# Linear attention and two expert layers: a ring of values of two units, middle values copied on GpSimd, another order of the query tiles

### Which function is being tuned?

```python
def phi(x):                                  # q, k, v: (4, 8, 576, 64)
    proj = np.einsum('bhsd,df->bhsf', x, w_phi)              # 128 features
    proj = proj - np.max(np.abs(proj), axis=-1, keepdims=True)
    return np.concatenate([np.exp(proj), np.exp(-proj)], axis=-1)
q_p, k_p = phi(q), phi(k)
kv = np.einsum('bhsf,bhsd->bhfd', k_p, v)
z = np.sum(k_p, axis=2)
num = np.einsum('bhsf,bhfd->bhsd', q_p, kv)
den = np.einsum('bhsf,bhf->bhs', q_p, z)[..., None] + 1e-06
x = num / den                                # to 2304 tokens of 512
# one of 8 experts (512 -> 1024 -> 512, relu) for each token, by the largest
# cosine of token and expert embedding, times its softmax weight
# then for all tokens: max(x @ w1, x @ w2, x @ w3) (768 wide) @ w_out
```

### Which lines change?

The values get a ring of two units (`VR`, 18 chunks) with six semaphores, and the loads are issued two thirds of a unit earlier, the keys one third. The four transfers per unit into `vm` are gone: `vm` has two buffers, and GpSimd writes them from `vs` with two `affine_select` that keep one half of the partitions and set the other to zero. The ring of exponentials has four buffers (`FR`) for keys and queries. On TensorE a step projects first, then turns the tile before it, then takes the numerators of the tile before that; the loop is one step longer. VectorE normalises and makes logits after the second `centre` of a step. At the start the matmul of the embeddings' squares comes before the first projection, and ScalarE's queue issues the embeddings before `w_phi`.

```diff
+    VR = 2
+    FR = 4
...
-                a("up_to_tiles", [P, 564])
-                vs = a("vs", [P, CH, 2 * VC])
-                vm = a("vm", [P, 2, 2, VC])
+                vs = a("vs", [P, VR * CH, 2 * VC])
+                vm = a("vm", [P, VR, 2, 2, VC])
...
-                kp = a("kp", [P, 3, 2, 4, FT])
+                kp = a("kp", [P, FR, 2, 4, FT])
...
             def load_v(i):
                 u, c3 = divmod(i, THIRDS)
-                if u:
-                    sp.wait_ge(kv_acc, summed_up((i - THIRDS + 1) * THIRD - 1))
-                chunks = slice(c3 * THIRD, (c3 + 1) * THIRD)
-                sp.dma_start(vs[:, chunks, 1:1 + 2 * HD], v[u, :, chunks].rearrange("p c h d -> p c (h d)")
-                             ).then_inc(v_in[c3], 16)
-                if c3 == 1:
-                    for b in range(2):
-                        rows = slice(b * HALF, (b + 1) * HALF)
-                        for h in range(2):
-                            sp.dma_start(vm[rows, h, b, 1 - h:1 - h + HD], v[u, rows, MID, h]).then_inc(vm_in, 16)
+                if u >= VR:
+                    sp.wait_ge(kv_acc, summed_up((i - VR * THIRDS + 1) * THIRD - 1))
+                at = u % VR * CH + c3 * THIRD
+                sp.dma_start(vs[:, at:at + THIRD, 1:1 + 2 * HD],
+                             v[u, :, c3 * THIRD:(c3 + 1) * THIRD].rearrange("p c h d -> p c (h d)")
+                             ).then_inc(v_in[i % (VR * THIRDS)], 16)
...
             load_v(0)
-            sp.wait_ge(ones_set, 2)
             load_v(1)
             load_k(3)
             sp.dma_start(taus[:, :], tau.partition_broadcast(P)).then_inc(tau_in, 16)
+            load_v(2)
+            load_k(4)
+            load_v(3)
             thirds = UNITS * THIRDS
             for i in range(thirds):
+                if i + 5 < thirds:
+                    load_k(i + 5)
                 if i + 4 < thirds:
-                    load_k(i + 4)
-                if i + 2 < thirds:
-                    load_v(i + 2)
+                    load_v(i + 4)
...
+            def middle(u):
+
+                chunk = u * CH + MID
+                pool.wait_ge(v_in[chunk // THIRD % (VR * THIRDS)], 16 * (u // VR + 1))
+                if u >= VR:
+                    pool.wait_ge(kv_acc, summed_up(chunk - VR * CH))
+                for b in range(2):
+                    values = vs[:, u % VR * CH + MID, :].rearrange("p (h c) -> p h c", h=2)
+                    one = nc.gpsimd.affine_select(out=vm[:, u % VR, :, b, :], in_=values, pattern=[[0, 2], [0, VC]],
+                                                  compare_op=ALU.is_ge, fill=0.0, base=(HALF - 1, -HALF)[b],
+                                                  channel_multiplier=(-1, 1)[b])
+                one.then_inc(vm_set, 1)
+
+            middle(0)
             constants()
-            for c in range(WC):
-                weight_low(0, c)
+            for m in range(KP + 1):
+                for u in range(1, UNITS):
+                    if m == (u * CH + MID) // BLOCKS - 1:
+                        middle(u)
+                c = m - A_HIGH // 2 - 1
+                if 0 <= c < WC:
+                    weight_low(0, c)
...
                     if c == MID:
-                        pe.wait_ge(vm_in, 64 * (u + 1))
+                        pe.wait_ge(vm_set, u + 1)
...
             keep_busy(7, one_f)
+            pe.wait_ge(emb_sq, 1)
+            nc.tensor.matmul(ke[:, 0:KD * 2 * E], one_f[:, :], esq[:, :], start=True, stop=True).then_inc(emb_sums, 1)
             pe.wait_ge(w_in, 16)
-            for m in range(KP + T + 1):
-                if m > KP:
+            pe.wait_ge(pads_set, 2)
+            for m in range(KP + T + 2):
+                if m < KP + T:
+                    project(m)
+                if m == KP + T:
+                    numerate(2 * (m - 2 - KP))
+                    numerate(2 * (m - 2 - KP) + 1)
+                if KP < m <= KP + T:
                     turn(2 * m - 2)
                     turn(2 * m - 1)
-                if m < KP + T:
-                    project(m)
-                if m == 0:
-                    pe.wait_ge(emb_sq, 1)
-                    nc.tensor.matmul(ke[:, 0:KD * 2 * E], one_f[:, :], esq[:, :], start=True, stop=True
-                                     ).then_inc(emb_sums, 1)
-                    pe.wait_ge(ones_set, 2)
+                if 1 <= m <= KP:
+                    accumulate(2 * m - 2)
+                    accumulate(2 * m - 1)
+                elif m >= KP + 2 and m != KP + T:
+                    numerate(2 * (m - 2 - KP))
+                    numerate(2 * (m - 2 - KP) + 1)
...
-                if 1 <= m <= KP:
-                    accumulate(2 * m - 2)
-                    accumulate(2 * m - 1)
-                elif m > KP:
-                    numerate(2 * (m - 1 - KP))
-                    numerate(2 * (m - 1 - KP) + 1)
...
+            act.dma_start(embd[:, :, :], emb_bd).then_inc(emb_in, 16)
             act.dma_start(wb[:, :], w_phi).then_inc(w_in, 16)
-            act.dma_start(embd[:, :, :], emb_bd).then_inc(emb_in, 16)
...
                 act.wait_ge(turned, n + 1)
-                if n >= 2:
-                    act.wait_ge(numerated, n - 1)
+                if n >= FR:
+                    act.wait_ge(numerated, n - FR + 1)
                 else:
-                    act.wait_ge(kv_acc, BLOCKS * (KSTEPS - 2 + n))
+                    act.wait_ge(kv_acc, BLOCKS * (KSTEPS - FR + 1 + n))
...
                 t = m - 2 - KP
-                if not odd and t >= 0:
-                    normalise(t)
                 if s < STEPS:
                     centre(s)
-                if not odd and t >= 0:
+                if odd and t >= 0:
+                    normalise(t)
                     dve.wait_ge(x_set, t + 1)
                     logits(t)
```

More of the change, by code:

```diff
@@ L84, in program @@
     UC = KD * 3 * P
+    assert KSTEPS % FR == 0
     assert HD == 64 and FT == P and CH == 9 and D == 512 and FF == 1024 and E == 8
@@ L267, in program @@
         k_in = [sem(f"k_in{i}") for i in range(KR)]
-        v_in = [sem(f"v_in{i}") for i in range(3)]
-        vm_in = sem("vm_in")
+        v_in = [sem(f"v_in{i}") for i in range(VR * THIRDS)]
+        vm_set = sem("vm_set")
         q_in = [sem(f"q_in{i}") for i in range(QR)]
@@ L418, in _ @@
             nc.gpsimd.memset(vs[:, :, 2 * VC - 1:2 * VC], 1.0).then_inc(pads_set, 1)
-            nc.gpsimd.memset(vm[:, :, :, :], 1.0)
             nc.gpsimd.memset(ident[:, :], 1.0).then_inc(pads_set, 1)
             pool.wait_ge(pads_set, 2)
[L422 to L426, removed]
             nc.gpsimd.affine_select(out=ident[:, :], in_=ident[:, :], pattern=[[-1, P]], compare_op=ALU.is_equal,
@@ L563, in accumulate @@
                     if c % THIRD == 0:
-                        pe.wait_ge(v_in[c // THIRD], 16 * (u + 1))
+                        pe.wait_ge(v_in[(u * CH + c) // THIRD % (VR * THIRDS)], 16 * (u // VR + 1))
                     if c == 0 and u >= 2:
@@ L567, in accumulate @@
                     if c == MID:
-                        pe.wait_ge(vm_in, 64 * (u + 1))
+                        pe.wait_ge(vm_set, u + 1)
                     for sg in range(2):
-                        features = kp[:, s % 3, sg, j, :]
+                        features = kp[:, s % FR, sg, j, :]
                         bank = kv[u % 2][h]
@@ L573, in accumulate @@
                             cols = slice(sg * 2 * VC, (sg + 1) * 2 * VC)
-                            values = vm[:, h].rearrange("p b c -> p (b c)")
+                            values = vm[:, u % VR, h].rearrange("p b c -> p (b c)")
                         else:
@@ L577, in accumulate @@
                             cols = slice((sg * 2 + b) * VC, (sg * 2 + b + 1) * VC)
-                            values = vs[:, c, h * VC:(h + 1) * VC]
+                            values = vs[:, u % VR * CH + c, h * VC:(h + 1) * VC]
                         for rows in SIDES:
@@ L628, in numerate @@
                         for b, rows in zip((first_b, second_b), SIDES):
-                            last = nc.tensor.matmul(nd[rows, h, cols], qp[:, n % 2, sg, j, rows],
+                            last = nc.tensor.matmul(nd[rows, h, cols], qp[:, n % FR, sg, j, rows],
                                                     kvs[:, g * KD + j, b, sg, h * VE:(h + 1) * VE],
@@ L879, in k_features @@
                 act.wait_ge(centred, s + 1)
-                if s >= 3:
-                    act.wait_ge(kv_acc, BLOCKS * (s - 2))
+                if s >= FR:
+                    act.wait_ge(kv_acc, BLOCKS * (s - FR + 1))
                 for sg in range(2):
-                    last = nc.scalar.activation(kp[:, s % 3, sg], cen[:, s % 2], ACT.Exp, scale=1.0 - 2 * sg)
+                    last = nc.scalar.activation(kp[:, s % FR, sg], cen[:, s % 2], ACT.Exp, scale=1.0 - 2 * sg)
                 last.then_inc(k_exp, 1)
@@ L887, in q_features @@
                 act.wait_ge(turned, n + 1)
```

(8 more changed lines are left out.)

### What does the profiler show before the change?

How to read it: one execution, slowest core, us unless ns; L and a number is a source line. 1 busy time by engine, 2 the same in 40 slices (tenths; PEclk the granted TensorE clock), 3 DMA queues, 4 the chain that set the end, 5 groups by cost and what they waited for, 6 DMA issues and landing times.

```text
span 806.2 us, 16892 instructions
## 1 busy us (share of the span) xinstructions
PE 780.7 (97%) x6536; PEld 697.8 (87%) x6536; DVE 351.3 (44%) x683; ACT 243.0 (30%) x483; POOL 261.9 (32%) x248
## 2 busy tenths in 40 slices
PE   8898999989999999999999999999999999999996
PEld 7788888777888888888888889989999999899994
DVE  5665788896445445435444453222302213122120
ACT  5676666643310244222222300111211111112111
POOL 1021124225884489644545970000010000100001
PEclk9999999999999999999999999999999999999999
DMA  4847364226771367133444311110011010100001
GB/s 131 256 123 238 103 189 130 80 68 207 230 229 51 140 238 259 60 118 132 136 174 155 144 58 31 63 40 27 17 50 27 26 39 13 52 0 13 27 1 39
DMA packets 54406, 82.93 MB, mean 103 GB/s; under 512 B 9088, under 2 KB 30720, under 8 KB 53568
## 3 DMA queue, kind: packets, MB, share of 16 engines
q1 hardware_dynamic: 39568, 39.09, 15.4%
q10 hardware_dynamic: 10752, 31.56, 10.9%
q0 software_dynamic: 4016, 11.29, 4.5%
HBM read 65.92 MB, written 16.01 MB: 102 GB/s over the span
## 4 chain that ended last, share of the span: by engine, by line
PE 88%; DVE 5%; DMA 3%; issue 2%; SPq 1%; ACT 0%; POOLq 0%; POOL 0%; DVEq 0%
PE up L808 9%; PE up L810 9%; PE up L809 9%; PE hp L750 6%; PE yp L777 6%; PE yp L775 6%; PE hp L752 6%; PE yp L776 6%; PE hp L751 6%; PE pj L554 4%; PE kv L580 4%; PE ht L760 3%; PE op L824 2%; PE op L826 2%; DVE mx L1060 2%; PE op L825 2%
## 5 line engine op out<-in xcount | busy, mean ns | idle before, releaser
L436 POOL TENSOR_TENSOR w<-raw,w 128x512 fp32r<-128x512 f32 x144 | 181.2, 1288 | 205.7 <-ACT w L928 205.7
L928 ACT CAST w<-raw 128x512 fp32r<-128x512 f32 x144 | 80.6, 619 | 187.7 <-DMA raw<-w 161.1
L522 POOL DMA_INDIRECT out<-os_,tag_s x18 | 17.5, 972 | 298.0 <-ACT os_ L1024 298.0
L808 PE MATMUL up<-yh,w 128*128 128x384 f32 x288 | 96.9, 336 | 0.0
L810 PE MATMUL up<-yh,w 128*128 128x384 f32 x288 | 96.4, 335 | 0.0
L809 PE MATMUL up<-yl,w 128*128 128x384 f32 x288 | 96.3, 334 | 0.0
L1391 DVE TENSOR_TENSOR m<-up,m 128x384 f32<-128x384 f32 x36 | 20.1, 557 | 174.1 <-PE up L810 174.1
L750 PE MATMUL hp<-w,xh 128*128 (+1 forms) x200 | 80.1, 401 | 1.3 <-DVE xl L1269 1.3
L1009 ACT COPY m<-up 128x384 f32<-128x384 f32 x36 | 17.2, 479 | 210.0 <-PE up L810 210.0
L775 PE MATMUL yp<-w,hh 128*128 (+1 forms) x200 | 80.5, 402 | 0.0
L777 PE MATMUL yp<-w,hh 128*128 (+1 forms) x200 | 78.5, 392 | 0.0
(11 more groups left out here) (212 smaller groups left out, 1444.0 us busy)
## 6 DMA issues: line engine op xcount, KB each, us to landing
raw<-w ACTq DMA_DIRECT2D x24, 1024.0 KB, 7.0
raw<-w SPq DMA_DIRECT2D x8, 1024.0 KB, 7.0
ys<-yo SPq DMA_DIRECT2D x25, 256.0 KB, 3.5
raw<-wx ACTq DMA_DIRECT2D x6, 1024.0 KB, 6.3
kr<-kx SPq DMA_DIRECT2D x24, 192.0 KB, 3.7
vs<-v SPq DMA_DIRECT2D x24, 192.0 KB, 3.8
qr<-qx SPq DMA_DIRECT2D x18, 256.0 KB, 4.0
xd<-xo SPq DMA_DIRECT2D x18, 256.0 KB, 2.9
```

The lines of the kernel that those rows point to most:

```text
L436: nc.gpsimd.tensor_tensor(half(m, LO)[:, cols], fetched(m)[:, cols], half(m, HI)[:, cols], ALU.subtract).then_inc(w_low, 1)
L808: nc.tensor.matmul(into, up_weight(HI, fm, k, j), yh[odd][:, k, :], start=k == 0, stop=False)
L928: nc.scalar.copy(half(n, HI)[:, cols], fetched(n)[:, cols]).then_inc(w_hi, 1)
```

### How fast was the old version?

| what | before |
| --- | --- |
| median of 3 runs (lowest, highest) | 809.35 us (808.14, 813.14) |
| the profiled execution: time, span | 808.0 us, 806.2 us |
| TensorE matmul, weight load | 780.7 us (97%), 697.8 us (87%) |
| VectorE, ScalarE, GpSimd busy | 351.3, 243.0, 261.9 us |
| TensorE busy, 0 to 15, 15 to 35, 35 to 60, 60 to 85 us | 12.21, 17.95, 23.11, 22.61 us |
| TensorE busy, 85 to 110, 110 to 130, 130 to 150 us | 24.31, 19.07, 18.39 us |
| VectorE busy, 110 to 130 us | 16.99 us |
| chain of waits: end of the projection at the stages' border, next turn | 83.12, 86.21 us |

### Did it help?

Run time went down by 1.6%.

The changed kernel takes 796.8 us (796.21 to 797.76, 3 runs) against 809.35 us; the ratio is 0.9842, with a 95% interval of 0.9806 to 0.9879. The profiled execution took 797.76 us, its span is 796.0 us. TensorE is busy for 776.5 us, 98% of it.

A forecast was written before the change was run, and what follows sets the result against it. The prediction took TensorE, busy for 97% of the span, to bound the kernel, so only its idle or slowly clocked time could be won: 809.35 - 5 - 1.5 - 1 - 3 + 1 = 799.9 us, predicted as 800.0 us, range 794 to 806.5 us.

The forecast's parts named there:

- The waits for loads: Key stage: TensorE stands still 4.6 us for values and 1.2 us for keys; 5 of these 5.8 us go.
- The clock: Key stage, behind its longest stall: granted clock of 0.93 over 25 us, 1.7 us to win, 1.5 us counted.
- The query stage: Query tiles: projecting first hides TensorE's wait for the last subtraction, 0.2 us on 16 tiles, 3 us.
- VectorE's 4.3 us per tile: Query stage: VectorE itself needs about 4.3 us per tile, against TensorE work of 4.44 us, so 0.2 us counted.
- The gap at the border of the stages: Between key and query stage, 83.1 to 86.2 us: projecting the first query tile ahead of the turns gives about 1 us.
- The start and the tail: Start waits for the embeddings' squares, last tiles' placing hides behind one numerator tile: together about 1 us lost.
- GpSimd's selects off the path: GpSimd's sixteen selects were said to lie off the path; no time was counted for them.
- The way to the other side: ScalarE and transfers limit the key stage, VectorE the query stage; later start and longer tail add 2 us: 811 us.

### Why was the prediction right in its direction and range, and where its terms missed?

The forecast was 800.0 us; the kernel took 796.8 us, 12.55 us less than before (809.35 us) and not 9.4. The main cause, that the key stage lost TensorE's waits for loads, was named. The terms were mis-sized both ways, and that their sum came so close is in part luck: the key stage gave 10.7 us where 6.5 were counted, the query stage 0.7 where 3 were counted, and a slow clock behind it took 1.9 us back that was not counted.

- **Main cause, shown by runs.** Before, values had room for one unit and were loaded about two thirds of a unit ahead, and the sync queue issued four small transfers per unit for the middle values (of the chunk that two batches share), which held it for 2.4 to 3.1 us, ahead of later loads. With both put back into the changed kernel it took 806.68 us against 796.8 us. With the ring of one unit alone it took 799.74 us, with the middle transfers alone 797.44 us. So 9.9 of the 12.55 us come from these two (8.6 by the ratios to the kernel before, run beside each), and either of the two cures alone gives most of it. Of the other 2.7 us, 1.5 are the order of the query tiles; the longer lead of the keys, the four buffers of exponentials and the new start were never put back alone.

| change put back or added | TensorE idle in the key stage | its last accumulation ends | time |
| --- | --- | --- | --- |
| none | 1.8 us | 74.4 us | 796.8 us |
| middle transfers | 2.1 us | 74.4 us | 797.44 us |
| ring of one unit | 5.1 us | 78.8 us | 799.74 us |
| ring of one unit, queue held 1.8 us per unit by six transfers of 16 bytes | 3.9 us | 77.8 us | 800.34 us |
| ring of one unit, queue held 2.7 us per unit by nine transfers of 12 bytes | 6.1 us | 81.0 us | 802.63 us |
| ring of one unit and middle transfers | 9.6 us | 83.7 us | 806.68 us |

- **The waits for loads, counted as 5 us, were too small.** The forecast added up two waits, 4.6 us for values and 1.2 us for keys, took 5 of the 5.8 as gone and left out 0.4 us for middle values. All are gone: TensorE's idle time in the stage was 8.1 us and fell to 1.8 us, 6.3 us less.
- **The clock, counted as 1.5 us, was more here and came back elsewhere.** Over the same key-stage matmuls the busy time fell from 72.72 to 67.96 us, 4.8 us, at a granted clock of 0.96 and then 1.00. With both load changes put back it was 69.4 us at 1.00, so some 3.3 of the 4.8 us go with the clock. The forecast had looked at 60 to 85 us alone; the projections of one step at 7.6 us took 1.97 us where those of others took 1.16. After, the clock was 0.89 in 146 to 161 us and 0.92 in 172 to 194 us. The mean of the whole span was 0.994 in both traces, so in this pair the clock is no net gain. That the waits had caused the low clock is not shown: with 9.6 us of idle time it was 1.00.
- **The query stage, counted as 3 us, gave 0.7: a step that failed.** It took 0.2 us from each of 16 tiles and set nothing against that at the two ends of the stage. Each stretch, by the starts of VectorE's normalisations (the last column has the old order of the query tiles put back into the changed kernel):

| stretch of the query stage | before | after | old order |
| --- | --- | --- | --- |
| last accumulation to the first normalisation | 5.96 us | 8.88 us | 5.96 us |
| first to seventeenth normalisation, 16 tiles | 78.55 us | 74.12 us | 78.57 us |
| from there to the end of the last numerators | 3.21 us | 3.99 us | 3.19 us |

The lines of these normalisations, two of before and two of after (timelines of VectorE):

```profile
91.08 0.77 DVE L1087 TENSOR_TENSOR xo<-nd,rec 128x584 f32<-128x584 f32 x1
169.63 0.77 DVE L1087 TENSOR_TENSOR xo<-nd,rec 128x584 f32<-128x584 f32 x1
```

```profile
83.28 0.77 DVE L1101 TENSOR_TENSOR xo<-nd,rec 128x584 f32<-128x584 f32 x1
157.40 0.77 DVE L1101 TENSOR_TENSOR xo<-nd,rec 128x584 f32<-128x584 f32 x1
```

The period of a tile fell by 4.43 / 16 = 0.28 us, more than counted. But TensorE now projects and turns one tile more before its first numerators, so the first normalisation comes 2.9 us later, and the end takes 0.8 us more. As the old order gives back all three stretches, they are the order's doing. With it the kernel took 798.27 us, so the order is worth 1.5 us in all.

The forecast also took VectorE's 4.3 us per tile as below TensorE's 4.44 us. VectorE also makes routes (the expert of each token) and places (its rank) for groups of tiles. From 105 us on the chain of waits runs through it: its tiles take 4.05 us (110.78 to 114.83) with neither, 5.27 us (105.51 to 110.78) with routes, on average (147.37 - 105.51) / 9 = 4.65 us. So VectorE, and no longer TensorE, sets the pace. Its waits for projections, 8.4 us in 90 to 160 us before, are gone; the only one left in 90 to 150 us after is for itself (waits of VectorE, before and after):

```profile
DVE mx L1060 <- PE pj L554: 8.4, 11, 0.9
```

```profile
DVE xo L1101 <- DVE rec L1092: 0.4, 1, 0.4
```

With the logits made twice on VectorE the kernel took 798.94 us, 2.1 us more, and in its trace VectorE took 0.2 us more for each of these nine tiles, about what the added reduction takes.

- **The gap at the border of the stages, counted as 1 us, was none: a step that was misread.** The forecast saw 83.1 to 86.2 us in the chain of waits before, between a projection and the next turn. That chain ran through VectorE; TensorE was accumulating meanwhile, busy for 3.02 of 3.09 us:

```profile
83.12:86.21 3.09, 3.02 (x85) 2.75 (x85) 2.90 (x5) 0.70 (x3) 0.00 (x0) 1.00 0.25 85
```

After, TensorE waits 0.9 us there for ScalarE's copy of the last sums.

- **The start and the tail, counted as 1 us lost.** The start came 0.33 us later (4.34 to 4.67 us). The tail from the last numerators to the first expert matmul became 0.7 us shorter. But the numerators of the last but one tile stand behind VectorE, since it normalises after both subtractions, and then ran at a granted clock of 0.68 (timelines of VectorE and TensorE after):

```profile
152.88 0.77 DVE L1101 TENSOR_TENSOR xo<-nd,rec 128x584 f32<-128x584 f32 x1
153.75 3.17 PE L642 MATMUL nd<-kvs,kp 128*64 128x73 f32 x64 [3.06 <-issue]
```

TensorE stood for 3.06 us and took 3.17 us for what takes 2.25 us elsewhere.

- **GpSimd's selects off the path: right.** The sixteen take 0.30 us each, and TensorE never waited for them.
- **The way to the other side came half true.** VectorE did become the limit of the query stage, but the key stage kept its gain: there TensorE waited 0.2 us for ScalarE's exponentials and not at all for transfers.

**What stays open** is how the 6.9 us between the ring of one unit without (799.74 us) and with the middle transfers (806.68 us) divide. Tiny transfers that held the queue as long gave 802.63 us, so some 3 us are likely queue time. The other 4 us belong to the data or packets of the middle transfers or lie within the spread, since the intervals of 802.63 us (0.9881 to 0.9934) and 806.68 us (0.9926 to 0.997) overlap. In 15 to 85 us a value load landed after a median of 4.0 us with the middle transfers and 3.5 us with tiny ones, but after 3.9 us in the changed kernel, which has neither, so the landing times don't decide it. With the transfers moved to GpSimd's queue the kernel took 806.1 us, with 4.9 us of waits for the middle values themselves, which leaves the split open.

Before, a middle transfer of 16 KB took a median of 2.5 us to land, a value load of 192 KB 3.8 us; issued by GpSimd, a middle transfer took 2.9 us. The Trainium skill, "DMA: Bandwidth & Descriptors", section "Anatomy of one DMA — SWDGE (gpsimd) path", puts a fixed cost of about 2 us on a transfer issued by GpSimd, most of it completion; the 2.9 us are of that size, and somewhat above it. The same page's "Rules for kernel authors" tells to coalesce many small transfers, as those under 64 KB pay mostly overhead; twelve times the bytes took 1.5 times as long here. With the ring of two units the middle transfers cost 0.6 us here by the medians, with the ring of one 6.9 us.

### What carries over to other kernels?

Small transfers can be costly when a load with a short lead stands behind them in the same queue (799.74 us without, 806.68 us with them), and nearly free when the lead is long (796.8 and 797.44 us): count the queue's issue time per round beside the landing time, and compare both with the lead. Two cures for one wait don't add up, so price a change by its wait and not by the number of cures. A reordering that makes a pipeline one tile deeper gains per tile and pays at both ends: here 4.4 us gained over 16 tiles, 2.9 us lost before the first and 0.8 us behind the last. Compare the other engine's whole work per tile, with its occasional parts, to the new period. And a gap in the chain of waits is no gap of TensorE until its busy time in that window says so.

### What did the runs show of the hardware?

- Issuing a transfer held the sync queue for 0.3 us when it moved 12 or 16 bytes in one row, and for 0.6 to 0.8 us when it was a middle transfer of 64 rows: nine of the former took 2.7 to 3.1 us, four of the latter 2.4 to 3.1 us.
- Idle time and a low clock are only loosely tied. With both load changes put back TensorE stood idle for 9.6 us in the key stage at a granted clock of 1.00, while the kernel before, with 8.1 us, had 0.96. The changed kernel's clock fell to 0.68 over the 3.17 us behind a stop of 3.06 us. It also was low at the first expert matmul (0.79 us against 0.50 us before), after the same preceding wait of 0.99 us as before. The Trainium skill, "TensorE: Matmul & The Clock Gate", section "What's actually happening", tells of an effective clock of 1.2 GHz cold and 2.4 GHz warm; these are the two levels seen (the next matmuls follow one another at 0.43 us and, warm, at 0.23 us).
